# Where VectorE makes the second pair's low halves: two moves in an attention, dense and expert kernel

### Which function is being tuned?

```python
def _moe_ref(x, w_in, w_out, g_ln):            # x: 2304 x 512
    h = x @ w_in                                # 512 x 1024
    e = np.exp(h - np.max(h, axis=-1, keepdims=True))
    solu = h * (e / (np.sum(e, axis=-1, keepdims=True) + 1e-09))
    mu = np.mean(solu, axis=-1, keepdims=True)
    var = np.mean((solu - mu) ** 2, axis=-1, keepdims=True)
    return ((solu - mu) / np.sqrt(var + 1e-06) * g_ln) @ w_out

def _moe2_ref(x, expert_emb, tau, w1, w2):      # 8 experts, top 1
    ...
    for e in range(E):
        mask = expert_idx == e
        h = np.maximum(x[mask] @ w1[e], 0.0)
        out[mask] = gate_w[mask, None] * (h @ w2[e])
```

### What does the change do?

VectorE's instructions stay the same in number and kind; two of its low-half splits move. At the end of the dense block, pair 2 of the star's weights is split after the last dense tile's low part, the first slot's x_lo and a copy of logits, not ahead of them. In each slot with splits, pair 1 is split after the low part of h's first half, not ahead of it, and pair 2 after the indices, the next slot's x_lo and the low part of h's second half, not ahead of them.

```diff
             def dve_slot(s, order=None, into=None, near=False):
                 if order is not None:
-                    split_lo(order, into, (0, 1))
+                    split_lo(order, into, (0,))
                 ht_lo_out(s, 0)
                 if order is not None:
-                    split_lo(order, into, (2,))
+                    split_lo(order, into, (1,))
                 index(s + 2, near)
                 xt_lo_out(s + 1)
                 ht_lo_out(s, 1)
                 dve.wait_ge(y_free, s + 1)
                 nc.vector.tensor_copy(idx[:, 1:2], perm[:, bass.ds(s, 1), 0].bitcast(I32))
                 if order is not None:
-                    split_lo(order, into, (3, 4, 5))
+                    split_lo(order, into, (2, 3, 4, 5))
                 y_out(s)
                 if order is not None:
                     split_lo(order, into, range(6, SPLITS))
...
-            split_lo(0, star_set, (1, 2))
+            split_lo(0, star_set, (1,))
             t_lo_out(17)
             xt_lo_out(0, XTP0)
             logits_out(16)
-            split_lo(0, star_set, range(3, 7))
+            split_lo(0, star_set, range(2, 7))
             logits_out(17)
```

### Where does the old version spend its time?

How to read it: one execution, slowest core, us unless ns; L and a number is a source line. 1 busy time by engine, 2 the same in 40 slices (tenths; PEclk the granted TensorE clock), 3 DMA queues, 4 the chain that set the end, 5 groups by cost and what they waited for, 6 DMA issues and landing times.

```text
span 652.5 us, 14707 instructions
## 1 busy us (share of the span) xinstructions
PE 630.4 (97%) x4214; PEld 522.2 (80%) x4215; DVE 441.0 (68%) x997; ACT 331.9 (51%) x716; POOL 225.2 (35%) x305
## 2 busy tenths in 40 slices
PE   5999999999999999999999988899999999999996
PEld 4888888888888888878888776678888878887875
DVE  6899898888459898989999868372222272227263
ACT  4888888987444444454444563362122262136252
POOL 4777777776112222121144273111111111111111
PEclk9999999999999999999999999999999999999999
DMA  6334443431301001011014161553311163117240
GB/s 193 95 112 111 132 128 103 121 107 47 131 33 66 32 32 64 32 41 57 33 59 153 32 145 41 187 163 80 130 48 42 39 226 111 48 40 252 84 163 27
DMA packets 33576, 61.02 MB, mean 94 GB/s; under 512 B 9713, under 2 KB 10865, under 8 KB 33410
## 3 DMA queue, kind: packets, MB, share of 16 engines
q1 hardware_dynamic: 29458, 49.77, 24.2%
q0 software_dynamic: 3936, 10.51, 4.9%
q10 hardware_dynamic: 144, 0.29, 0.2%
HBM read 47.24 MB, written 13.84 MB: 94 GB/s over the span
## 4 chain that ended last, share of the span: by engine, by line
PE 79%; DVE 8%; ACT 6%; issue 4%; DMA 3%; ACTq 0%; DVEq 0%; POOL 0%; POOLq 0%; SPq 0%
PE H L1469 15%; PE OE L1630 14%; PE HE L1630 13%; PE OUT L1527 13%; PE O L1443 6%; PE ring L1429 6%; PE S L1411 4%; PE HTP L1624 2%; ACT prob L644 2%; PE TR L1547 2%; DMA raw<-in_w 2%; PE S L1403 1%; ACT wx L738 1%; DVE wx L1271 1%; PE XTP L1608 1%
## 5 line engine op out<-in xcount | busy, mean ns | idle before, releaser
L1630 PE MATMUL OE<-wx,t_hi 128*128 (+1 forms) x320 | 103.3, 404 | 3.1 <-DVE t_lo L1292 1.9
L522 POOL TENSOR_SCALAR prob<-prob,rinv 128x512 f32<-128x512 f32 (+2 forms) x144 | 91.0, 648 | 41.6 <-DVE rinv L894 41.4
L1630 PE MATMUL HE<-wx,x_hi 128*128 (+1 forms) x320 | 101.1, 397 | 0.5 <-DVE x_lo L1287 0.3
L644 ACT ACTIVATE prob<-S,nmax 128x512 f32<-128x512 f32 (+2 forms) x144 | 77.8, 563 | 28.8 <-DVE nmax L879 27.9
L1026 DVE SCALAR_TENSOR_TENSOR dot<-x,emb_b 128x512 bf16<-128x512 f32 x120 | 90.6, 789 | 0.0
L1527 PE MATMUL OUT<-wx,t_hi 128*128 128x512 f32 x288 | 89.4, 391 | 1.0 <-DVE t_lo L1016 1.0
L1469 PE MATMUL H<-wx,x_hi 128*128 128x512 f32 x288 | 81.0, 403 | 0.6 <-ACT prob L644 0.3
L787 ACT ACTIVATE scr<-HE 128x512 f32<-128x512 f32 x40 | 23.9, 597 | 92.7 <-PE HE L1630 91.5
L1630 PEld LDWEIGHTS OE<-wx,t_hi 128*128 128x128 f32 x320 | 57.1, 188 | 15.5 <-issue 4.2
L1630 PEld LDWEIGHTS HE<-wx,x_hi 128*128 128x128 f32 x320 | 58.5, 188 | 12.5 <-issue 0.7
L1292 DVE TENSOR_TENSOR t_lo<-HTP,t_hi 128x512 fp32r<-128x512 f32 x40 | 27.6, 690 | 59.1 <-ACT t_hi L792 59.1
(11 more groups left out here) (208 smaller groups left out, 1220.8 us busy)
## 6 DMA issues: line engine op xcount, KB each, us to landing
raw<-in_w SPq DMA_DIRECT2D x40, 512.0 KB, 4.9
x_rows<-x SPq DMA_DIRECT2D x18, 256.0 KB, 2.3
k_raw<-in_kT SPq DMA_DIRECT2D x15, 288.0 KB, 3.2
vm<-in_v_main SPq DMA_DIRECT2D x16, 256.0 KB, 2.5
wraw<-in_w_moe SPq DMA_DIRECT2D x16, 256.0 KB, 3.3
x_rows_ahead<-x SPq DMA_DIRECT2D x14, 256.0 KB, 2.1
q_raw<-in_qT SPq DMA_DIRECT2D x16, 144.0 KB, 3.0
q_raw<-in_qT SPq DMA_DIRECT2D x16, 128.0 KB, 2.7
```

The lines of the kernel that those rows point to most:

```text
L522: nc.gpsimd.tensor_scalar(p, p, rinv[:, r:r + 1], 1.0, ALU.mult, ALU.mult).then_inc(norm_done, 1)
L644: nc.scalar.activation(to, scores_of(name), ACT.Exp, bias=nmax[:, r:r + 1], accum_out=psum_[:, r:r + 1]).then_inc(exp_done, 1)
L1630: mm = T.matmul(to, x[:, k, :], wx[:, bass.ds(par, 1), part, chunk, :].rearrange("p o n -> p (o n)"), start=(first and n == 0), stop=(last ...
```

### What were the times without the change?

| what | value |
|---|---|
| time, median of 3 runs (lowest, highest) | 659.18 us (656.45, 659.5) |
| the profiled execution: its own time, its span | 654.35 us, 652.5 us |
| TensorE matmul (PE) busy | 630.4 us, 97% of the span |
| VectorE (DVE) busy | 441.0 us, 68% |
| ScalarE (ACT) busy | 331.9 us, 51% |
| GpSimd (POOL) busy | 225.2 us, 35% |
| granted TensorE clock, mean of the span | 0.998 |
| VectorE splits of expert weights (L1271) | 40, mean 1223 ns |
| loads of expert weight pairs (raw<-in_w) | 40, 512 KB each, 4.9 us median from issue to landing |

### What happened to the run time?

About level: a run takes 0.39% more time than it did.

The changed kernel takes 660.22 us (median of 11 runs, 656.95 to 663.32) against 658.04 us before (656.45 to 659.92). The ratio is 1.0039, 95% interval 1.0022 to 1.0055: it is slower by 0.4%, about 2.6 us by the ratio (the medians lie 2.2 us apart). The profiled execution took 656.95 us with a span of 655.2 us, 2.7 us more than the span before. TensorE's mean granted clock was 0.997, against 0.998.

A forecast was written before the change was run, and what follows sets the result against it. TensorE, busy for 97% of the span, was taken to bound the kernel, so only its gaps could change. The dense block's -1.0 us and the slots' +1.6 us sum to +0.6 us: 659.6 us, range 656.2 to 662.4.

The forecast's parts named there:

- the slots' term: Four slots with splits: next relu 0.2 to 0.8 us later, about +0.4 us in each slot, +1.6 us.
- The gain in the dense block: End of the dense block: nearly the whole 1.03 us gap before the last tile's second product goes, -1.0 us.
- the half microsecond that was to be won at the front: In a slot with splits, TensorE's gap around t_lo: half a microsecond can go, four times, -2.0 us at best.
- looked at pair 2: In the slots, pair 2 comes directly ahead of pair 3; pair 6's load, some 2.5 us later, runs beside pair 7's.

### Why was the prediction right in its range and its signs, and the slots' term too small?

The prediction was a time within 0.5% of before, 659.6 us, made of a gain at the end of the dense block and a larger loss in the four slots in which VectorE splits the next expert's weights. Measured were 660.22 us against 658.04, a ratio of 1.0039 (1.0022 to 1.0055). Both terms had the right sign, and both were larger than forecast. That 659.6 lies so near 660.22 is in part luck. It was reckoned from 659.18 us, the median of the three runs known then, 1.1 us above that of all eleven; the difference forecast was +0.6 us, and +2.6 us (1.4 to 3.6) was measured; and the larger gain hid part of the larger loss. The times in us below are worked out from the ratios to the kernel before.

**The gain in the dense block, forecast at 1.0 us, is 2.2 us.** With that move alone the kernel took 654.55 us against 656.97 (ratio 0.9966, 0.9952 to 0.9980). One microsecond of it is the gap in front of the last dense tile's second product, which is gone. The rest fits TensorE's clock: in two of the four profiles of kernels that keep the gap, the granted clock is at half of full speed (1.2 GHz of 2.4) at once or within 2 us behind it, and the stretch from that product to the first slot's transposes takes 12.6 to 12.7 us, against 11.0 us at full clock; over the runs the mean granted clock rose from 0.9947 to 0.9972 when the gap went. A straight line through the 26 runs of the kernel before gives some 0.3 us for each 0.001 of mean clock, so this rise would be worth about 0.7 us, an estimate. How often the clock falls was seen only in these means and in single traces.

**The loss in the slots, forecast at 1.6 us, is the main cause of the slower time: 5.6 us (3.5 to 7.8) with that move alone.** Its way was as forecast. An expert's weights come in eight pairs of 512 KB. Pairs 4 to 7 are loaded into the buffers that the splits of pairs 0 to 3 set free; the load of pair 7 ends the chain over ScalarE's last casts to the next slot's relu, for which TensorE waits. The step that failed was the size. The forecast had pair 3's split 0.4 us later, and took 0.2 to 0.8 us as the delay of relu, of which some 0.4 us a slot was to be left. In the trace of the third slot pair 3 is 0.08 us later and relu 0.74 us later (14.43 us behind the slot's first relu, against 13.69), nearly all because the load of pair 7 takes 4.37 us in place of 3.70. And the half microsecond that was to be won at the front was 0.32 us: that is all that TensorE had waited there. So each slot with splits lost 0.7 to 1.0 us, 3.3 us in four, of which 0.6 us came back behind them. The slots' move alone made them 4.7 us longer in its own trace, with one fall of the clock to half behind a wait for relu that cost 1.5 us more.

**It is the sharing of the DMA engines that costs.** With the load of pair 6 cut to an eighth (the rest of the pair is left out), the changed kernel fell from 1.0039 to 0.9960 of the time before, 5.2 us, with every split where the change had put it, and pair 7's load took 3.2 to 3.6 us. The same cut in the kernel before took off 0.9 us or nothing. The splits let the loads out, and late splits leave the DMA engines idle first and full at the end. Here are the six stretches of 2 us that begin 2 us after the first relu of the third slot with splits, before and then after. A row has the stretch and its length; the busy us and instructions of TensorE's matmuls, its weight loads, VectorE, ScalarE and GpSimd; then the granted clock, the DMA engines' busy share and the GB/s.

```profile
588.09:590.09 2.00, 1.69 (x11) 1.20 (x9) 2.00 (x3) 2.00 (x4) 0.00 (x0) 1.00 0.53 130
590.09:592.09 2.00, 2.00 (x11) 1.69 (x12) 1.56 (x4) 0.99 (x3) 0.17 (x1) 1.00 0.83 227
592.09:594.09 2.00, 2.00 (x11) 1.63 (x10) 1.57 (x3) 2.00 (x3) 0.85 (x1) 1.00 0.82 264
594.09:596.09 2.00, 2.00 (x11) 1.63 (x10) 2.00 (x3) 0.79 (x1) 0.00 (x0) 1.00 0.87 333
596.09:598.09 2.00, 2.00 (x10) 1.67 (x9) 1.97 (x3) 1.06 (x1) 0.00 (x0) 1.00 0.84 281
598.09:600.09 2.00, 2.00 (x10) 1.50 (x8) 0.88 (x2) 1.37 (x2) 1.24 (x1) 1.00 0.91 338
```

```profile
589.65:591.65 2.00, 2.00 (x13) 1.66 (x12) 1.56 (x2) 2.00 (x4) 0.00 (x0) 1.00 0.42 146
591.65:593.65 2.00, 2.00 (x13) 1.65 (x12) 1.58 (x4) 1.52 (x3) 0.78 (x1) 1.00 0.55 163
593.65:595.65 2.00, 2.00 (x10) 1.67 (x9) 2.00 (x4) 1.30 (x2) 0.24 (x1) 1.00 0.88 260
595.65:597.65 2.00, 2.00 (x10) 1.63 (x10) 2.00 (x3) 1.06 (x1) 0.00 (x0) 1.00 0.66 217
597.65:599.65 2.00, 2.00 (x11) 1.63 (x10) 1.39 (x2) 0.49 (x1) 0.00 (x0) 1.00 1.04 362
599.65:601.65 2.00, 1.71 (x8) 1.07 (x6) 1.16 (x1) 1.48 (x2) 1.03 (x1) 1.00 1.03 390
```

In the first 8 us 1.91 MB moved before ((130 + 227 + 264 + 333) x 2 us) and 1.57 MB after; the rest has to go in the last 4 us, where the engines are busy all the time. Pair 7, the last of its expert's pairs, left 1.1 us behind pair 6 after the change, against 3.5 us before; the next expert's first loads, let out 10.5 us behind the relu in both kernels, take part of these last 4 us too. The Trainium skill, page "DMA: Bandwidth & Descriptors", section "Queues, rings and completion order", says that on each DMA engine the descriptors of one ring are consumed in order. By that, pair 7's load starts behind what is left of pair 6's; the trace agrees as far as pair 7's load went from 4.37 to 3.47 us when pair 6's was cut.

**The forecast looked at pair 2 and left out pair 1.** With pair 1 alone moved behind the first low part, pair 2 right behind it, the kernel took 658.97 us against 656.97 (ratio 1.0033, 1.0016 to 1.0050); with the dense move beside it, the gain of the dense move was lost (1.0010, 0.9989 to 1.0031). Pair 7's load left 0.3 to 0.4 us earlier there and took 4.0 to 5.4 us. In the first slot with splits, the load of pair 5, which pair 1's split lets out, left 1.2 us later behind the slot's first relu and pair 6's 0.5 us later, so that three loads left within 3.8 us, not 5.3. It would be the same crowding, but none of these loads was cut to show it. In the traces this makes the four slots 1.4 us longer in both kernels, all but at most 0.2 us of it in the first two; the runs show losses of 2.2 and 2.9 us against the kernels without pair 1's move. Part of the difference would be falls of the clock (the mean granted clock was 0.9930 with pair 1's move alone, 0.9947 before), but that was not measured by itself.

**What became of the dense gain in the whole change.** In the profiled execution the first slots ran 1.0 us ahead and lost it at the third gather (the fetch of a slot's 128 tokens by index), which took 6.39 us instead of 5.39 beside four weight loads and landed at the same time as before. In the trace of the dense move alone it took 5.65 us and most of that microsecond was kept; with the dense gap in place it took from 5.39 to 6.58 us. So this loss seems one of single runs. Over the runs, the two moves measured alone add up to 5.6 - 2.2 = 3.4 us, and the whole change to 2.6 us (1.4 to 3.6), which agrees within the intervals.

### What carries over to other kernels?

A step that frees a buffer also starts a transfer: before putting it behind something more urgent, follow the chain from its release over the load to the next wait, and count the bytes that all transfers behind it must move before the deadline, not only the release of the last one. Late releases leave the DMA engines idle and then crowd them, so the last load lands later even where it was let out on time. Split a change with several moves: here the move at the end of the dense block alone is 2.2 us faster than before, and the moves in the slots took more than that away.

### What did the runs show of the hardware?

TensorE's granted clock fell to 0.50 behind short gaps, in some executions and not in others: after a gap of 1.04 us in front of the last dense tile's second product (the same gap, 1.03 us, was followed by full clock in the profile before), after a wait of 1.93 us for relu, after a wait of 2.7 us for a gather, and 1 us behind another such wait of 2.56 us. Waits of 1.3 to 1.9 us for relu and one of 2.69 us for a gather, in the changed kernel's own profile, were followed by full clock. A fall lasted 3 to 4 us and cost 1.5 to 1.7 us, more than the gap of 1 us itself.
